# A test of whether the next tile exists, around the part of the expert loop that works ahead

### Which function is being tuned?

```python
def _moe2_ref(x, expert_emb, tau, w1, w2):
    ...
    expert_idx = np.argmax(logits, axis=1)
    ...
    for e in range(E):                       # E = 8
        mask = expert_idx == e
        if not mask.any():
            continue
        h = np.maximum(x[mask] @ w1[e], 0.0)             # 512 -> 1024
        out[mask] = gate_w[mask, None] * (h @ w2[e])     # 1024 -> 512
```

### What does the change do?

In the looped tiles, hidden values of t+1 and rows of t+2 on TensorE, and what ScalarE and VectorE do for them, stand behind a test `tiles > t + 1`; the same work of tiles 0 and 1 is not tested. On GpSimd the test `tiles > t + i`, which held gather and scatter, is made two: `tiles > t + i + 1` for the gathers and `tiles > t + i` for the scatter. GpSimd's wait for TensorE's transpose of the rows goes with the gathers.

```diff
@@ GpSimd
             with pool.Fori(2, RTILES + 1, 2) as t:
                 for i in range(2):
-                    with pool.If(tiles > t + i):
+                    with pool.If(tiles > t + i + 1):
                         pool.wait_ge(xt_mm, t + i + 1)
                         gather(t + i + 2, i)
                         gather_gate(1 - i)
+                    with pool.If(tiles > t + i):
                         scatter(t + i, i)
@@ TensorE, expert_tile
                 transpose_h(t)
-                expert_hidden(t + 1, 1 - i, k_next)
-                transpose_x(t + 2, i)
+                if isinstance(t, int):
+                    expert_hidden(t + 1, 1 - i, k_next)
+                    transpose_x(t + 2, i)
+                else:
+                    with pe.If(tiles > t + 1):
+                        expert_hidden(t + 1, 1 - i, k_next)
+                        transpose_x(t + 2, i)
                 expert_out(t, i, k)
@@ ScalarE, expert_tile
                 split_next(t + 1, W1_QUARTERS)
-                relu(t + 1)
-                copy_x(t + 2, i)
+                if isinstance(t, int):
+                    relu(t + 1)
+                    copy_x(t + 2, i)
+                else:
+                    with act.If(tiles > t + 1):
+                        relu(t + 1)
+                        copy_x(t + 2, i)
@@ VectorE, expert_tile
                 split_next(t + 1, W1_QUARTERS)
-                copy_x(t + 2, i)
+                if isinstance(t, int):
+                    copy_x(t + 2, i)
+                else:
+                    with dve.If(tiles > t + 1):
+                        copy_x(t + 2, i)
                 scale_y(t, i)
```

### What does the profiler show before the change?

One profiled execution on the slowest core, in us unless ns is written; L12 is line 12 of the kernel. 1 busy time (PEld: TensorE's weight loads), 2 busy tenths in 40 slices (PEclk: granted clock), 3 DMA queues, 4 the chain that ended last, 5 costly groups with the idle time before them and its releaser, 6 DMA issues.

```text
span 1467.6 us, 23736 instructions
## 1 busy us (share of the span) xinstructions
PE 1411.4 (96%) x6869; PEld 1156.8 (79%) x6870; DVE 622.7 (42%) x1313; ACT 551.3 (38%) x908; POOL 198.0 (13%) x315
## 2 busy tenths in 40 slices
PE   8999999999999999999999998799999999999997
PEld 7788887887887888888878887777777777777775
DVE  4544444444444444454444467732212263223511
ACT  3544534434444445344343352332211252222411
POOL 2110000000000000000000001423332243333422
PEclk9999999999999999999999998799999999999998
DMA  4330001001001000000000002442111272212210
GB/s 160 102 88 16 29 16 44 14 1 44 15 0 44 15 14 29 15 15 29 14 26 3 1 29 70 166 147 72 43 43 35 65 259 91 67 43 95 87 36 30
DMA packets 66644, 77.59 MB, mean 53 GB/s; under 512 B 44561, under 2 KB 44593, under 8 KB 66481
## 3 DMA queue, kind: packets, MB, share of 16 engines
q1 hardware_dynamic: 51744, 40.39, 9.0%
q0 software_dynamic: 9792, 27.82, 5.8%
q10 hardware_dynamic: 5072, 8.93, 1.7%
HBM read 59.28 MB, written 18.89 MB: 53 GB/s over the span
## 4 chain that ended last, share of the span: by engine, by line
PE 75%; DMA 9%; issue 6%; DVE 5%; POOL 2%; ACT 1%; POOLq 1%; DVEq 1%; ACTq 0%
PE PS L532 25%; PE PS L516 25%; PE PS L651 14%; DMA x_g<-moe_rows,gather_idx 9%; PE PS L483 2%; PE PS L498 2%; DVE y_g L1224 2%; PE PS L459 2%; PE PS L607 2%; PE PS L477 1%; POOL carrier L387 1%; POOL gather_idx L393 1%; DVE sel_b L1159 1%; PE PS L492 1%; PE PS L503 0%
## 5 line engine op out<-in xcount | busy, mean ns | idle before, releaser
L969 DVE TENSOR_TENSOR g_lo<-relu_g,g_hi 128x512 fp32r<-128x512 f32 (+1 forms) x144 | 95.5, 663 | 401.4 <-ACT g_hi L753 401.2
L740 ACT ACTIVATE relu_g<-PS 128x512 f32<-128x512 f32 (+1 forms) x144 | 82.6, 574 | 414.7 <-PE PS L516 401.0
L532 PE MATMUL PS<-wout_hi,g_hi 128*128 128x512 f32 x544 | 227.9, 419 | 2.0 <-DVE g_lo L969 1.9
L516 PE MATMUL PS<-xt_hi,win_hi 128*128 128x512 f32 (+1 forms) x576 | 218.1, 379 | 1.5 <-DVE xt_lo L916 1.5
L516 PE MATMUL PS<-xt_hi,win_lo 128*128 128x512 f32 (+1 forms) x576 | 217.7, 378 | 0.0
L516 PE MATMUL PS<-xt_lo,win_hi 128*128 128x512 f32 (+1 forms) x576 | 217.3, 377 | 0.0
L532 PE MATMUL PS<-wout_hi,g_lo 128*128 128x512 f32 x544 | 212.9, 391 | 0.0
L532 PE MATMUL PS<-wout_lo,g_hi 128*128 128x512 f32 x544 | 212.2, 390 | 0.0
L977 DVE CUSTOM_DVE_ANT_0 junk<-y_sb,emb 128x512 bf16<-128x512 f32 x256 | 176.2, 688 | 6.3 <-DVE logit_blk L977 2.0
L625 PE MATMUL PS<-we_hi,xg_hi 128*128 (+1 forms) x312 | 126.8, 407 | 0.7 <-issue 0.3
L516 PEld LDWEIGHTS PS<-xt_hi,win_hi 128*128 128x128 f32 x576 | 108.3, 188 | 22.7 <-DVE xt_lo L916 2.3
(11 more groups left out here) (218 smaller groups left out, 1861.8 us busy)
## 6 DMA issues: line engine op xcount, KB each, us to landing
we_raw<-in_moe_w_dram SPq DMA_DIRECT2D x28, 1024.0 KB, 5.3
moe_rows<-y_sb ACTq DMA_DIRECT2D x32, 256.0 KB, 2.2
x_tok<-in_x_dram SPq DMA_DIRECT2D x60, 128.0 KB, 2.6
y_sb<-in_moe_w_in_dram POOLq DMA_DIRECT2D x8, 512.0 KB, 3.9
y_sb<-in_moe_w_out_dram POOLq DMA_DIRECT2D x8, 512.0 KB, 3.9
emb<-in_moe_expert_emb_dram SPq DMA_DIRECT2D x1, 2048.0 KB, 12.0
x_g<-moe_rows,gather_idx POOLq DMA_INDIRECT x40, 3.4
gate_g<-gates,gather_idx POOLq DMA_INDIRECT x39, 2.6
```

Source lines behind the costliest of these rows:

```text
L516: last = nc.tensor.matmul(PS[:, f % 2, 0:n], w[:, c, f * P:(f + 1) * P], v[:, c, 0:n], start=(m == 0), stop=(m == 3 * CD - 1))
L532: last = nc.tensor.matmul(PS[:, YB + t, :], v[:, f % 2, t * P:(t + 1) * P], w[:, f, :], start=(f == 0 and m == 0), stop=(f == CF1 - 1 and ...
L740: nc.scalar.activation(relu_t[:, 0:n], PS[:, f % 2, 0:n], ACT.Relu).then_inc(relu_done, 1)
L969: nc.vector.tensor_tensor(g_lo[:, f % 2, 0:n], g_full[:, 0:n], g_hi[:, f % 2, 0:n].bitcast(F32), ALU.subtract).then_inc(glo_done, 1)
```

### How long did it take before?

| | |
|---|---|
| time, median of 3 (lowest, highest) | 1467.59 us (1463.72, 1468.36) |
| profiled execution, its span | 1467.6 us |
| PE busy | 1411.4 us, 96% |
| DVE, ACT, POOL busy | 622.7 (42%), 551.3 (38%), 198.0 us (13%) |
| granted TensorE clock, last four of 40 slices, in tenths | 9, 9, 9, 8 |
| L625, each of three kinds of product | x312, that is 39 tiles of 8 |
| L651, each of three kinds of product | x304, that is 38 tiles of 8 |

### Faster or slower?

Change in run time: -0.59%.

The changed kernel takes 1459.12 us (median; 1457.35 to 1459.61), the kernel before 1467.97 us (1463.72 to 1468.65) in the same comparison. The ratio is 0.9941, 95% interval 0.9929 to 0.9953: 8.85 us less, by the interval 6.9 to 10.4 us. The profiled execution has a span of 1456.9 us beside 1467.6, so 10.7 us less.

A forecast was written before the change was run, and what follows sets the result against it. It took a once-per-tile ring (output products, scaling, carrier, scatter, gather, transposes) as the bound, TensorE following closely. 7.4 plus 1.4 us saved, less 0.5 for tests, gave 8.3 us net: 1459.3 us, between 1454.5 and 1465.

The forecast's parts named there:

- The last output products begin 7.4 us earlier: Last tile, TensorE: without empty hidden products and the gather wait, output products can begin at about 1446.85, 7.4 us earlier.
- one term: Last tile, TensorE: skipping the hidden products and the 3.45 us gather wait together, booked as 7.4 us.
- 1.4 of 1.9 us come back from the clock: Last 24 output products: 7.59 us against 5.67 a tile before; with less idling, 1.4 of these 1.9 us return.
- The tests on TensorE, ScalarE and VectorE and the second one on GpSimd cost nothing: 36 looped tiles: added tests stand where engines wait anyway, so nothing is added except 0.5 us behind the last scatter.
- The rival: Every tile: tests hold up issuing on the ring, 0.58 us each, 21 us in all, about 1480 us; slower 0.06.
- The gain was booked on TensorE alone, none on GpSimd: Last tile: the 8.8 us saved all come from TensorE's output products beginning earlier and running faster.
- 0.5 us for skipped tests at the end: Behind the last scatter: skipped tests add 0.5 us, the only cost counted.
- The sum: Whole kernel: 8.8 us saved less 0.5 us for skipped tests, 8.3 us net.
- The main term: Last tile, TensorE: output products begin 7.4 us earlier, needing only the low half of h.
- the clock's term: Last 24 output products, TensorE: less idling brings back 1.4 us of the 1.9 us lost.

### Why was the prediction right?

The main cause of the measured 8.85 us is the last tile, and in it a wait. TensorE used to compute hidden values of a tile that doesn't exist and then waited 3.45 us for a gather two tiles ahead that nobody needed, and the output products of the last real tile stood behind that wait. From the scaling of the last tile but one to that of the last it took 18.62 us before and 9.31 after, in the profiled executions. In that stretch 5.6 us of hidden products, 3.45 us of waiting and 1.1 us of transposes went, a gap of 2.58 us came, and the output products took 1.7 us less.

- **The last output products begin 7.4 us earlier, as soon as VectorE has written the low half of h.** Right. By the start of the first product, from which the prediction reckoned, it is 7.24 us (10.86 us after the start of the transposes of h before, 3.62 after). They begin 0.27 us behind the low half; 0.12 had been assumed.
- **The wait, not the work, is what has to go first.** The prediction took both away in one term; the runs tell them apart. With the hidden products skipped and the wait for the gather kept the ratio was 0.9999 (0.9989 to 1.0009): the removed 5.6 us turned into idle time, and the wait grew from 3.45 to 9.23 us. With the wait skipped and the products kept 6.4 us were saved (ratio 0.9955, 0.9938 to 0.9973). With both, 8.85.
- **The last 24 products ran slow after the wait, and 1.4 of 1.9 us come back from the clock.** Right in direction and near in size, but the 1.9 was one execution's. The granted clock before was 0.50 from 1452 us on, while TensorE still idled (3.45 us in all), and 0.52 from 1454 to 1459, so nearly all at the lower level (1.2 GHz); after the change, where it idled 2.58 us, it was 1.00. But among three profiles with the old last tile and a wait of 3.45 to 3.49 us the last 24 products took 7.59, 6.50 and 5.61 us: in a single execution the term is 0 to 2 us.

  How often the clock falls, more executions tell: with the wait filled by products that nobody needs the mean granted clock was 0.991 or 0.992 in all 11, and 0.987 to 0.990 in 13 of 15 without, and the kernel with the wait filled wasn't slower (ratio 0.9991, 0.9982 to 1.0000) though its last output products began 1.2 us later. So on that chip the fall was very probably the usual case. Without any fall the old last tile was 16.19 us long, 6.9 more than after the change. If nothing else differs, the other 2.0 of the 8.85 us are the clock's, the slow transposes included, an estimate; with GpSimd left as before 7.8 us were saved, and by the same reckoning the clock's share is 0.9.

  The Trainium skill, in TensorE: Matmul & The Clock Gate, part 1, says that the activity window is free-running, so that the moment of a transition varies; it says so of a kernel's first products. The three profiles agree with it in mid-kernel: like waits, unlike losses. No run here shows the window itself.
- **The tests on TensorE, ScalarE and VectorE and the second one on GpSimd cost nothing.** Right within what can be measured (2.1 us in all). With the tests in place and nothing skipped the ratio was 1.0004 (0.9994 to 1.0014). The rival, tests that hold up issuing by 0.58 us a tile and a time of about 1480 us, is excluded: the interval allows 0.06 us. The likely reason, not tested by itself, is that the tests stood where their engines were ahead of their data: on TensorE ahead of hidden products behind which it waited for a gather anyway (0.7 us a time), on GpSimd ahead of the scatter's wait for VectorE of about 8 us (263.1 us in 33 waits). The Trainium skill, in Advanced Engine Details and Errata, control flow timing, gives about 108 ns for a compare-and-branch. Worked out from that, an estimate, 36 tests in the open would be 3.9 us; that is above the 2.1 us the interval allows, so part of it was hidden, or a test is shorter here.
- **The gain was booked on TensorE alone, none on GpSimd.** Right, as far as can be seen. With GpSimd left as before and only the other three engines changed the kernel took 1459.88 us, ratio 0.9949 (0.9934 to 0.9965), and its last tile was the same 9.31 us.
- **0.5 us for skipped tests at the end.** No sign of them, and too small to matter: from the last scaling to the end it took 5.22 us before and 5.06 after. Why they don't show was not tried; the last scatter is landing at that time.

The sum was 8.3 us and the time 1459.3 us; measured 8.85 and 1459.12. The main term and its mechanism are shown by the runs. That the total came within 0.2 us is in part luck, as the clock's term was read off one execution and can be anything from 0 to 2 us in another.

### What carries over to other kernels?

In a staggered loop look at the last turn by itself: work ahead of an item that doesn't exist costs little by its busy time and much by the wait that it brings ahead of real work. Find the wait that ends last and remove that one; work in its shadow is free until it has gone (0 us gained alone, 2.8 us once the wait was away). The tests cost nothing that could be measured where their engines waited for another engine behind them, so they could stand in every turn though they pay off once. Give each piece of work the test of its own tile: here the rows of two tiles ahead stand behind the test for one tile ahead, and one wait of 0.97 us for rows that nobody needs is left in the last turn but one. And profile the same kernel twice before you price one wait: its loop took 483.5 and 481.0 us, its last tile 18.62 and 17.57.

### What did the runs show of the hardware?

- The fall of the clock wasn't a fixed price of a wait. Waits of 3.45, 3.49 and 3.46 us cost 2.0, 0.9 and 0.0 us in the products behind them; one of 9.23 us cost 2.0, too (7.58 us), no more than that of 3.45. With no wait the products took 5.61 and 5.62 us. Where the wait of 3.46 us cost nothing, the granted clock was 1.00 all through it; where that of 3.45 us cost 2.0, it was 0.50 in its last 1.5 us and until 1458 us.
- GpSimd's gap between the carrier and the scatter is about 0.58 us in the tiles before (19.6 us in 34 scatters, the longest 0.6), but 3.21 us in the last tile but one, in all eight profiles (3.21 or 3.22). Before and after:

```profile
1448.06 1.02 POOL L409 DMA_INDIRECT out_dram<-y_g,scatter_idx  x1 [3.21 <-issue]
```
```profile
1446.83 1.02 POOL L409 DMA_INDIRECT out_dram<-y_g,scatter_idx  x1 [3.21 <-issue]
```

  The useless gather stood behind it, so these 2.6 us more are most of the 3.45 us that TensorE waited in the last tile, where a tile earlier it waited 0.97. Without it the change would have been worth about 2.6 us less, an estimate. Its cause is open; no run was made on it. A transfer it is not: from 1443 to 1449 us the trace of the kernel before has no DMA packet.
- A product of a 128x128 fp32 identity with itself stands in the trace as two records, and 24 of them took 5.36 us, so 0.22 us each, while 8 transposes of h, 128x128 too, took 1.03, 0.13 us each.
